# Block-causal attention ahead of two MLP layers: transposed probabilities instead of a second score pass

## The diff under test

Scores are computed once, with queries on the partitions. ScalarE exponentiates them with the row maximum as bias and the row sum accumulated beside it, TensorE transposes the probabilities in 128-column blocks against the identity, and VectorE and ScalarE copy the transposed blocks from PSUM to a new buffer probT. The value product takes v as its stationary operand (64 columns; head 0 writes output partitions 0 to 63 and head 1 partitions 64 to 127) and probT as the moving one, so its result comes out transposed: it is copied to SBUF and transposed back. TensorE, VectorE and ScalarE each run a fixed order of steps for one pair of heads, in which steps of pair i and pair i-1 alternate, over all eight PSUM banks. q and k of a head arrive in one transfer, in one of four raw buffers; GpSimd rounds both and makes the low queries, VectorE makes the low keys. The tables of the Fourier stage, which share memory with the raw buffers, are loaded near the end of attention instead of near its start.

```diff
-MASKED = -8.0e9
+MASKED = -1.0e9
...
+PT_COLS = 4 * PT_STEP + S
+PROB_COLS = HD + sum(HD + P * t for t in range(1, NT))
+SPLIT_COL = HD + 2 * P
...
+        S_BANK = ((None, 2, 0, 3, 6), (None, 7, 2, 5, 0))
+        SMALL_BANK = 4
+        T_BANK = ((6, 3, 1, 0), (5, 4, 1, 2))
+        V_BANK = (4, 5)
+        OT_BANK = (7, 6)
...
+        def pe_scores(pe, p, h, t, free):
...
+            wait_operands(pe, p, h)
...
+            o = operand(p, h)
+            a = tile_start(t)
+            parts = [(0, S // 2), (S // 2, S)] if t == NT - 1 else [(0, max(width(t), 256))]
             for i, (c, d) in enumerate(parts):
...
+                for q, k in ((q_pair, k_pair), (q_mask, k_mask)):
+                    m = nc.tensor.matmul(psum[S_BANK[h][t] + i][:, 0:d - c], q[:, o, a:a + P], k[:, o, c:d],
                                          start=q is q_pair, stop=q is q_mask)
...
+        def pe_small_scores(pe, p, free):
...
+            for h in range(2):
+                wait_operands(pe, p, h)
...
+            for h in range(2):
+                o = operand(p, h)
+                for q, k in ((q_pair, k_pair), (q_mask, k_mask)):
+                    m = nc.tensor.matmul(psum[SMALL_BANK][HD * h:HD * h + HD, 0:HD], q[:, o, 0:HD].bitcast(F32),
+                                         k[:, o, 0:HD].bitcast(F32), start=q is q_pair, stop=q is q_mask)
+            m.then_inc(s_small, 1)
...
+        def act_exp(act, p, h, t):
...
+            after(act, max_done[h][t], p)
+            after(act, recip_done, p - 2)
+            for g in ({4: 0, 3: 1, 2: 2, 1: 2}[t], 3):
+                after(act, t_done[h][g], p - 1)
+            c = column(h, t)
+            dst, src = prob[:, h, prob_start(t):prob_start(t) + width(t)], s_cols(h, t)
+            if t == NT - 1:
                 dst = dst.rearrange("p (a c) -> p a c", a=2)
...
+                                 accum_out=row_sum[:, p % 2, c:c + 1]).then_inc(exp_done[h][t], 1)
...
+        def pe_transposes(pe, p, h, g, free):
...
+            for t in ((4,), (3,), (2, 1), (4, 3, 2, 1))[g]:
+                after(pe, exp_done[h][t], p)
+            if g == 1 and h:
+                after(pe, exp_small, p)
...
+            bank = psum[T_BANK[h][g]]
+            if g == 3:
+                for t in range(1, NT):
+                    a = prob_start(t) + P * t
+                    m = nc.tensor.transpose(bank[0:HD, P * t - P:P * t], prob[:, h, a:a + HD], ident[:, :])
+            else:
+                at = 0
+                for t in ((4,), (3,), (2, 1))[g]:
+                    for j in range(t):
+                        a = prob_start(t) + P * j
+                        m = nc.tensor.transpose(bank[:, at:at + P], prob[:, h, a:a + P], ident[:, :])
+                        at += P
+                if g == 1 and h:
+                    m = nc.tensor.transpose(bank[0:HD, at:at + P], prob[:, 0, 0:HD], ident[:, :])
+            m.then_inc(t_done[h][g], 1)
...
+        def move(eng, copy, p, h, g):
...
+            after(eng, t_done[h][g], p)
+            after(eng, pv_done[1], p - 1)
+            if g:
+                after(eng, pv_done[0], p - 1)
+            if p == 0:
+                eng.wait_ge(cleared, 1)
+            bank = psum[T_BANK[h][g]]
+            if g == 0:
+                m = copy(keys_of(h, tile_start(4), 4), bank[:, 0:4 * P].rearrange("p (j r) -> p j r", r=P))
+            elif g == 1:
+                m = copy(keys_of(h, tile_start(3), 3), bank[:, 0:3 * P].rearrange("p (j r) -> p j r", r=P))
+                if h:
+                    m = copy(probT[0:HD, :, 0:HD], bank[0:HD, 3 * P:4 * P].rearrange("p (h r) -> p h r", h=2))
+            elif g == 2:
+                copy(keys_of(h, tile_start(2), 2), bank[:, 0:2 * P].rearrange("p (j r) -> p j r", r=P))
+                m = copy(probT[:, h, tile_start(1):tile_start(1) + P], bank[:, 2 * P:3 * P])
+            else:
+                m = copy(half_keys(h, 0, HD), bank[0:HD, :].rearrange("p (t r) -> p t r", r=P)[:, :, HD:P])
+            m.then_inc(moved[h][g], 1)
...
+        def pe_values(pe, p, half, free):
...
+            s = p % 2
+            pe.wait_ge(load_v[s], 16 * (p // 2 + 1))
+            for h in range(2):
+                for g in ((1, 2, 3), (0, 1, 3))[half]:
+                    after(pe, moved[h][g], p)
...
+            a, b = ((0, SPLIT_COL), (SPLIT_COL, S))[half]
+            last = (2, 4)[half]
+            for j in range(last + 1):
+                q = max(a, P * j)
+                for h in range(2):
+                    m = nc.tensor.matmul(psum[V_BANK[half]][HD * h:HD * h + HD, q - a:b - a],
+                                         v_sb[:, s, j, HD * h:HD * h + HD],
+                                         probT[:, h, PT_STEP * j + q:PT_STEP * j + b], start=j == 0, stop=j == last)
+            m.then_inc(pv_done[half], 1)
+        def move_out(eng, copy, p, half):
...
+            after(eng, pv_done[half], p)
+            after(eng, ot_done, p - 1)
+            a, b = ((0, SPLIT_COL), (SPLIT_COL, S))[half]
+            copy(out_t[:, a:b], psum[V_BANK[half]][:, 0:b - a]).then_inc(out_done[half], 1)
+        def pe_out_rows(pe, p, free):
...
+            for half in range(2):
+                after(pe, out_done[half], p)
...
+            for t in range(1, NT):
+                nc.tensor.transpose(psum[OT_BANK[0]][:, P * t - P:P * t], out_t[:, tile_start(t):tile_start(t) + P],
+                                    ident[:, :])
+            nc.tensor.transpose(psum[OT_BANK[1]][0:HD, 0:P], out_t[:, 0:HD], ident[:, :]).then_inc(ot_done, 1)
...
+            r = recip[:, p % 2, 2:2 * NT].unsqueeze(2).to_broadcast([P, 2 * NT - 2, HD])
+            nc.vector.tensor_tensor(x_raw[:, b % 2, q, 1:NT, :].rearrange("p t (h c) -> p (t h) c", h=2),
...
+        def dve_low_keys(dve, p, h):
...
+            o = operand(p, h)
+            dve.wait_ge(rounded, 2 * (2 * p + h) + 1)
+            nc.vector.scalar_tensor_tensor(k_pair[0:HD, o, :], raw[0:HD, o, 0, :], SCALE,
+                                           k_pair[0:HD, o, :].bitcast(F32), ALU.mult, ALU.subtract
+                                           ).then_inc(low_keys[h], 1)
...
                 def load_head(u):
-                    p, h = divmod(u, 2)
-                    for r in (0, HD):
-                        sp.dma_start(k_raw[r:r + HD, h, :], kT[p, h]).then_inc(load_qk[h], 16)
-                        sp.dma_start(q_raw[r:r + HD, h, :], qT[p, h]).then_inc(load_qk[h], 16)
+                    sp.dma_start(raw[:, u % SLOTS, :, :], kq[u // 2, u % 2]).then_inc(load_raw[u % SLOTS], 16)
...
+                def split(u):
                     p, h = divmod(u, 2)
...
+                    o = operand(p, h)
+                    pool.wait_ge(load_raw[o], 16 * (u // SLOTS + 1))
+                    if p > 1:
+                        for t in range(1, NT):
+                            after(pool, s_done[h][t], p - 2)
+                        after(pool, s_small, p - 2)
+                    nc.gpsimd.tensor_scalar(k_pair[:, o, :], raw[:, o, 0, :], SCALE, 1.0, ALU.mult, ALU.mult
+                                            ).then_inc(rounded, 1)
+                    nc.gpsimd.tensor_scalar(q_pair[:, o, :], raw[:, o, 1, :], 1.0, 1.0, ALU.mult, ALU.mult
+                                            ).then_inc(rounded, 1)
                     pool.wait_ge(rounded, 2 * u + 2)
...
+                    nc.gpsimd.tensor_tensor(q_pair[HD:P, o, :], raw[HD:P, o, 1, :],
+                                            q_pair[HD:P, o, :].bitcast(F32), ALU.subtract).then_inc(low_queries, 1)
...
+                def copy(dst, src):
+                    return nc.scalar.activation(dst, src, ACT.Copy)
...
                     for rows, n in ((q_mask, 0), (k_mask, 1)):
...
+                        copy(rows[HD:P, u, :], prob[HD:P, 0, S * n:S * n + S]).then_inc(mask_done, 1)
+                act.wait_ge(mask_done, 2 * SLOTS)
+                for i in range(-1, PAIRS + 1):
+                    act_exp(act, i - 1, 0, 3)
+                    act_small_exp(act, i - 1)
+                    act_exp(act, i - 1, 0, 2)
+                    move(act, copy, i - 1, 1, 3)
+                    move(act, copy, i - 1, 1, 0)
+                    move(act, copy, i - 1, 0, 2)
+                    move(act, copy, i - 1, 0, 1)
+                    move(act, copy, i - 1, 0, 0)
+                    act_exp(act, i, 1, 1)
+                    act_exp(act, i, 1, 2)
+                    act_exp(act, i, 1, 3)
+                    act_exp(act, i, 1, 4)
+                    act_exp(act, i, 0, 4)
+                    move_out(act, copy, i - 1, 1)
+                    act_exp(act, i, 0, 1)
                 for g in range(B // 2):
                     for b in range(2):
...
+                for i in range(-1, PAIRS + 1):
+                    dve_max(dve, i, 1, 1)
+                    dve_max(dve, i, 1, 2)
+                    dve_max(dve, i, 1, 3)
+                    dve_max(dve, i, 1, 4)
```

(197 more changed lines are left out.)

293 lines of the change are left out of this document (95 added, 198 removed).

## The computation

```python
# attention: batch 4, 8 heads, 576 positions, head size 64, blocks of 64 positions
scores = scale * np.matmul(q, k.transpose(0, 1, 3, 2))
scores = np.where(block_i >= block_j, scores, -1000000000.0)
scores = scores - np.max(scores, axis=-1, keepdims=True)
attn = np.exp(scores)
attn = attn / (np.sum(attn, axis=-1, keepdims=True) + 1e-09)
x = np.matmul(attn, v)                    # then heads side by side: 4 x 576 x 512
# first layer
mixed = np.real(np.fft.fft(np.fft.fft(x, axis=1), axis=2))
u = x + mixed
x = u + np.maximum(layernorm(u) @ w_ch1, 0.0) @ w_ch2         # 512 -> 2048 -> 512
# second layer
u = x + (x.transpose(0, 2, 1) @ U @ V).transpose(0, 2, 1)     # rank 32
out = u + np.maximum(u @ w_ch1, 0.0) @ w_ch2
```

## Where the time went without the edit

| what | value |
|---|---|
| measured time | 1184.8 us |
| the profiled execution's own time | 1184.84 us |
| its span in the profile | 1183.0 us |
| TensorE busy | 1162.7 us (98%) |
| VectorE, ScalarE, GpSimd busy | 368.6, 471.0, 661.8 us |
| first score product starts (L254) | 14.53 us |
| last value product ends, Fourier products start (L1030) | 260.22 us |
| TensorE, 150 to 200 us | 49.83 us busy, 393 matmuls |
| same stretch: VectorE, ScalarE, GpSimd | 27.68, 23.29, 30.83 us busy |
| granted TensorE clock, every stretch read | 1.00 |

### One profiled run, no edit

The page is one execution under the profiler, slowest core; times in us unless marked ns, Lnnn a source line. Parts: engine busy times, 40 slices in busy tenths (PEclk is TensorE's granted clock), DMA queues, the critical chain, the costliest instruction groups (busy, mean ns, idle before and its releaser), DMA issues.

```text
span 1183.0 us, 17391 instructions
## 1 busy us (share of the span) xinstructions
PE 1162.7 (98%) x6484; PEld 1022.7 (86%) x6484; DVE 368.6 (31%) x810; ACT 471.0 (40%) x902; POOL 661.8 (56%) x565
## 2 busy tenths in 40 slices
PE   4999999999999999999999999999999999999998
PEld 3888888876689999999999899598999989999997
DVE  2555555533363232322322221432212112121211
ACT  4444444421133443443444343344443444444332
POOL 4337474724356566666567566155556656655664
PEclk9999999999999999999999999999999999999999
DMA  9757575618010000000000043100000000000000
GB/s 220 172 149 190 150 183 144 143 36 274 1 46 1 1 2 1 1 1 1 0 0 0 0 125 125 36 1 1 27 1 27 1 1 27 0 27 0 27 1 27
DMA packets 58557, 64.02 MB, mean 54 GB/s; under 512 B 25777, under 2 KB 34995, under 8 KB 58493
## 3 DMA queue, kind: packets, MB, share of 16 engines
q1 hardware_dynamic: 58392, 62.85, 19.5%
q10 hardware_dynamic: 100, 0.32, 0.1%
HBM read 44.27 MB, written 4.72 MB: 41 GB/s over the span
## 4 chain that ended last, share of the span: by engine, by line
PE 96%; SPq 1%; DMA 1%; DVE 0%; ACT 0%; POOL 0%; issue 0%; POOLq 0%
PE scores_ps L419 34%; PE scores_ps L433 23%; PE bank L433 11%; PE bank L352 9%; PE scores_ps L324 5%; PE scores_ps L254 5%; PE scores_ps L1042 3%; PE scores_ps L448 1%; PE scores_ps L557 1%; PE scores_ps L1061 1%; DMA q_raw<-qT 1%; PE bank L1061 1%; PE scores_ps L1064 1%; SPq L620 0%; DMA batch_sel<-sel_tab 0%; PE bank L557 0%
## 5 line engine op out<-in xcount | busy, mean ns | idle before, releaser
L473 POOL TENSOR_TENSOR w_lo<-w_raw,w_hi 128x512 fp32r<-128x512 f32 x192 | 248.8, 1296 | 266.5 <-ACT w_hi L469 266.5
L504 DVE SCALAR_TENSOR_TENSOR h_lo<-scores_ps,h_hi 128x384 fp32r<-128x384 f32 x192 | 107.0, 557 | 545.3 <-ACT h_hi L500 545.3
L482 POOL TENSOR_TENSOR w_lo<-w_raw,w_hi 128x512 fp32r<-128x512 f32 x192 | 247.5, 1289 | 42.5 <-ACT w_hi L478 41.2
L419 PE MATMUL scores_ps<-inT_hi,w_hi 128*128 128x384 f32 x768 | 260.6, 339 | 0.0
L419 PE MATMUL scores_ps<-inT_hi,w_lo 128*128 128x384 f32 x768 | 258.7, 337 | 0.0
L419 PE MATMUL scores_ps<-inT_lo,w_hi 128*128 128x384 f32 x768 | 257.8, 336 | 0.0
L500 ACT ACTIVATE h_hi<-scores_ps 128x384 fp32r<-128x384 f32 x192 | 94.5, 492 | 265.2 <-PE scores_ps L419 265.2
L478 ACT ACTIVATE w_hi<-w_raw 128x512 fp32r<-128x512 f32 x192 | 121.0, 630 | 155.5 <-PE bank L433 155.5
L433 PE MATMUL scores_ps<-w_hi,h_lo 128*128 128x512 f32 x384 | 152.4, 397 | 0.0
L433 PE MATMUL scores_ps<-w_lo,h_hi 128*128 128x512 f32 x384 | 151.6, 395 | 0.0
L419 PEld LDWEIGHTS scores_ps<-inT_hi,w_hi 128*128 128x128 f32 x768 | 144.3, 188 | 7.2 <-issue 0.2
(11 more groups left out here) (104 smaller groups left out, 1469.5 us busy)
## 6 DMA issues: line engine op xcount, KB each, us to landing
k_raw<-kT SPq DMA_DIRECT2D x64, 144.0 KB, 3.0
q_raw<-qT SPq DMA_DIRECT2D x64, 144.0 KB, 3.0
v_sb<-v_tiles SPq DMA_DIRECT2D x32, 160.0 KB, 3.7
k_mask<-k_pair SPq DMA_DIRECT2D x32, 144.0 KB, 2.9
q_mask<-q_pair SPq DMA_DIRECT2D x32, 144.0 KB, 3.3
w_raw<-w1a SPq DMA_DIRECT2D x16, 256.0 KB, 5.4
w_raw<-w2a SPq DMA_DIRECT2D x16, 256.0 KB, 5.9
w_raw<-w1b SPq DMA_DIRECT2D x16, 256.0 KB, 2.7
```

Source lines behind the costliest of these rows:

```text
L419: m = nc.tensor.matmul(hid_ps[r][:, 0:CN], a[:, r, kd, :], b[:, parity, kd, :], start=kd == 0 and b is inT_hi and a is w1_hi, stop=kd == K ...
L473: nc.gpsimd.tensor_tensor(w1_lo[:, slab % 2, :, :], w1_raw[:, slab, :, :], w1_hi[:, slab % 2, :, :].bitcast(F32), ALU.subtract).then_inc(w ...
L482: nc.gpsimd.tensor_tensor(w2_lo[:, slab % 2, :], w2_raw[:, slab, :], w2_hi[:, slab % 2, :].bitcast(F32), ALU.subtract).then_inc(w2_lo_done, 1)
L504: nc.vector.scalar_tensor_tensor(h_lo[:, slab % 2, :], hid_ps[slab % 2][:, 0:CN], 0.0, h_hi[:, slab % 2, :].bitcast(F32), ALU.max, ALU.sub ...
```

## A guess before measuring

TensorE was taken to bound attention: a pair falls from 15.0 to 12.7 us, saving 37 us over sixteen pairs. Less about 3 us of later start and some 7 us of fill and drain, net 27 us: 1158 us, range 1137 to 1195.

## Measured

Faster: a run takes 3.9% less time than it did.

The kernel takes 1138.29 us (median of four runs, 1137.34 to 1141.08) against 1184.74 us before in the same comparison: a ratio of 0.9612, 95% interval 0.9595 to 0.9629, or 46.4 us less. The forecast was 1158 us, with a range of 1137 to 1195 us. The profiled execution took 1137.34 us, its span 1135.4 us.

What follows compares the result with a forecast made beforehand.

Steps and rivals of the forecast that it cites:

- the two heads' value products run side by side: In attention, both heads' value products overlap in different halves of the array's columns: 3.1 us a pair; three times as likely.
- The price of a value column: Value products in attention: 0.98 ns a moving column, from ten instructions of 289 columns taking about 2.8 us.
- The strongest way to the other side: In attention, the halves don't run side by side: 15.9 us a pair, kernel about 1209 us; slower by over 0.2% got 0.25.
- The time of a pair: TensorE in attention: 12.7 us a pair of heads after the change against 15.0 before, saving 37 us over sixteen pairs.
- switches and waits: TensorE in attention: 1.3 us a pair for switches between kinds of product and waits on copies.
- Transposes: TensorE in attention: 34 transposes a pair at 0.12 us each, 4.1 us.
- Copies out of PSUM by VectorE and ScalarE: In attention, VectorE and ScalarE get copies, an estimated 9 us a pair each, close enough to 12.7 to cause some waits.
- Filling and draining: Attention's deeper pipeline of pairs: some 7 us lost to fill and drain it.
- The later start: Start of the kernel: about 3 us later because rounding moves to the slower GpSimd.

## Looking back

### Why the direction was right and the size short

**What made the kernel faster.** Attention was bound by TensorE before, at 15.0 us a pair of heads without gaps, and still is, but for the waits told below. After, an undisturbed pair takes 10.80 us: one score pass instead of two (8.4 to 4.2 us), 34 transposes more (3.6 us), and value products at 3.0 instead of 6.4 us. Over 16 pairs this made attention 48.9 us shorter, from 245.7 to 196.8 us. The saved score pass and the transposes nearly cancel by these sums; the cheaper value products make the rest. That TensorE's work was the cause was shown by putting work back: with every score product issued twice the kernel took 1178.3 us, 40.0 of the 46.4 us gone, although every other engine did the same work as after the change. How the gain splits among the three terms is read from the traces, not from runs that change one of them alone, other than for the order of the value products.

**That the two heads' value products run side by side** was assumed at odds of three to one. It holds, and fully: the two heads' instructions start within 0.007 us of each other, and the next two follow 0.216 us later for 256 columns, the same 0.84 ns a column that one head alone takes. With the same instructions ordered head by head, the value blocks of a pair grew from 3.01 to 4.94 us and the kernel took 1160.0 us. The Trainium skill, page "TensorEngine Tiling (Array Packing)", section on key properties, says that different tiles can load weights and multiply in parallel; this agrees. The head by head order still overlaps a little where the heads change, so without any overlap the blocks would take about 5.7 us by estimate (4.94 + 2 x 0.38). The saving from 6.4 to 5.7 us needs no overlap: 32 instructions with 200 moving columns on average, at 0.84 ns a column, replace 60 with 65 columns, which took 0.107 us each (6.4 us for 60), or 1.6 ns a column.

**The price of a value column was too high.** The forecast took 0.98 ns a column, the mean of ten Fourier instructions with 289 columns, and got 6.3 us a pair one after another and 3.1 us side by side. In that group of ten six distances are 0.24 to 0.25 us, 0.84 ns a column, and the four at its start and end are 0.33 to 0.35 us and raise the mean. The value products cost the same 0.84 ns, so 6,400 columns in two halves take 2.7 us, and with some 0.15 us for the first and last instruction of each of the two blocks 3.0 us. That the forecast's 3.1 us met 3.01 us is in part luck: a column was too dear, and the ends of the blocks had no term of their own. The strongest way to the other side was put at 1209 us, with the two heads' products one after another. The kernel whose heads don't alternate takes 1160.0 us, still 2.1% faster than before: 4.94 us for the blocks instead of 6.3, and less for transposes and for filling, as below.

**The time of a pair was 0.5 us too long.** The sum was 11.4 us of products and 1.3 us for switches and waits, 12.7 us. The measured mean is 12.22 us: 10.80 us of products, switches between kinds included, and 1.4 us for waits and for the products that ran at half the clock behind the long ones. Transposes cost 0.106 us each instead of 0.12. The 1.3 us was nearly met in size, but by another cause than the one it was charged for, which is luck. Copies out of PSUM by VectorE and ScalarE were to cause the waits, and these cost TensorE nearly nothing (0.3 and 0.6 us in the whole attention). What it waited for, 13.8 us in seven waits, was the copy of the rounded high parts to the mask operand, behind 576 KB loads in the same queue. Without the reloads the copies landed in 2.7 us instead of 7.0, and the kernel took 1120.2 us. Moving GpSimd's folds out of the way changed nothing (1138.2 us), and cutting each load into four made it slower (1146.0 us).

**Filling and draining was the term that failed.** The forecast of 1158 us was 20 us above the measured 1138.3 us, at the low end of its range. It charged 7 us for filling and draining to the new kernel and nothing to the old one. Of the old kernel's 245.7 us of attention, 16 pairs of 15.02 us are 240.3, so it had 5.4 us of its own; the new one has 196.8 - 16 x 12.22 = 1.3 us. Instead of a loss of 7 us this is a gain of 4: 11 us of the 20 us. The 0.5 us a pair make another 8 us. The stages behind attention changed by 1 us.

**The later start had the wrong reason.** The first product started 2.4 us later in the profile, against 3 us forecast because rounding moves to a slower GpSimd. But rounding 128x576 took 0.67 us (median) on ScalarE before and on GpSimd after, so that was not the reason. In four variants with the same start the first product came at 15.2 to 15.8 us, against 14.5 us before, so half or more of the 2.4 us may be scatter between executions. What causes the rest stays open.

### What to carry to other kernels

Price a restructured stage by the busiest engine's instructions from start to start, and charge fill and drain to both kernels. A value product with 64 output rows is worth putting in alternation on both halves of the array, with the wide operand moving. When a stage gets faster, its transfers come closer together: check which small transfer on the critical loop sits in a queue behind a large one, since there part of the gain is given back. Cutting the large one into more issues did not help here.

### What the runs showed of the hardware that was not expected

- An fp32 instruction of 128 moving columns or more costs 0.84 to 0.85 ns a moving column from start to start in a run of its kind, whether its stationary operand has 64 columns (0.216 us for 256) or 128 (0.243 us for 289 in the Fourier stage, 0.109 us for 128 in a transpose). Two with 64 stationary columns in different halves run at once, each at this price.
- In the old kernel a value instruction of only 65 moving columns follows the one before after 0.112 us where its stationary operand has 128 columns and after 0.058 us where it has 64. So with few moving columns the width of the stationary operand counts.
- Score products of 288 columns start 0.24 us apart from 18.8 to 20.7 us, at the start of attention, and 0.13 us apart in undisturbed pairs. The old kernel has the same 0.24 us at its start. This is the spacing of the 1.2 GHz level (0.24 us at 164 us, where the granted clock was 0.50), but for the first products the view shows 1.00: read the spacing too, and not the clock alone.
- After idle gaps of TensorE of 2.62, 2.77 and 4.01 us the granted clock was 0.50 for a while, the 1.2 GHz level; after gaps of 0.87 to 1.34 us it stayed at 1.00, the 2.4 GHz level. A third of a pair is transposes (3.6 of 10.8 us), and in undisturbed pairs the clock was 1.00 throughout.
- Row sums beside the exponential are not free on ScalarE: each is an instruction of its own of 202 ns, 25.9 us in all, off the critical path here.
